# The first block of the dense layers: W_out split by ScalarE and VectorE, the block's low part by GpSimd, id stores counted apart from y stores

## What was changed

Four things change in `experts_and_dense`.

- The id stores count on a semaphore of their own, `ids_stored` (32 for a tile), and `y_stored` counts the y store alone (16 for a tile). In a tile VectorE waits for the former ahead of the copy of the scatter ids, for the latter ahead of its y copies.
- GpSimd no longer splits W_out. In block 0, which is taken out of the loop on ScalarE and VectorE (`peeled=1`), ScalarE casts one of twelve pieces of 512 columns after each square of the first twelve groups, and VectorE subtracts it after its own subtraction of the group. TensorE waits for the twelfth piece ahead of the output of block 0.
- The low part of block 0 (`yT[1]`) is made by GpSimd, where the split of W_out was. Those of the other blocks stay on VectorE.
- VectorE's waits for gathers and y stores move from ahead of block 0 to between the first group's square and its subtraction.

```diff

     x_scaled, xt_full, xt_hi, xt_lo = sem("x_scaled"), sem("xt_full"), sem("xt_hi"), sem("xt_lo")
     h_full, h_hi, h_lo = sem("h_full"), sem("h_hi"), sem("h_lo")
-    y_full, y_out, y_stored = sem("y_full"), sem("y_out"), sem("y_stored")
+    y_full, y_out = sem("y_full"), sem("y_out")
+    y_stored, ids_stored = sem("y_stored"), sem("ids_stored")
     gather_ready, scale_ready, scatter_ready = sem("gather_ready"), sem("scale_ready"), sem("scatter_ready")
     w_hi, w2_hi = sem("w_hi"), [sem(f"w2_hi{i}") for i in range(2)]
     W2_PIECE = HALF_W // 2
...
     o_full, o_copied, ids_loaded, ids_ready = sem("o_full"), sem("o_copied"), sem("ids_loaded"), sem("ids_ready2")
     stored = [sem(f"stored{i}") for i in range(2)]
     row_free = [sem(f"row_free{i}") for i in range(2)]
-    whi_ready = sem("whi_ready2")
+    w_out_hi, w_out_lo = sem("w_out_hi"), sem("w_out_lo")


     H_AHEAD, Y_AHEAD, S_AHEAD = 1, 1, 16
     R_AHEAD, G_AHEAD, O_AHEAD = BANKS, 2, 2
-    Y_STORES = 3 * 16
+    ID_STORES = 2 * 16
+    W_OUT_PIECES = 12
+    W_OUT_PIECE = 2 * HALF_W // W_OUT_PIECES
     PASSES = ((0, 0), (1, 0), (0, 1))
     M_TILES = N_TOK // DENSE
     SUBS = DENSE // P
...
             for b in range(2):
                 expert(b, E - 2 + b)

-    def all_blocks(eng, block):
-        with eng.Fori(0, M_TILES - 1) as m:
+    def all_blocks(eng, block, peeled=0):
+        for m in range(peeled):
+            block(m, False)
+        with eng.Fori(peeled, M_TILES - 1) as m:
             block(m, False)
         block(M_TILES - 1, True)

...
     @block.sync
     def _(sp):
         sp.sem_inc(y_stored, S_AHEAD)
+        sp.sem_inc(ids_stored, S_AHEAD)

         def prepare(b, e, t0):
             if isinstance(e, int):
...
             whole = SUB - 1
             sp.dma_start(id_dram[bass.ds(at, whole * P), :].rearrange("(i p) o -> p i o", p=P),
                          scatter_now[:, 0:whole].rearrange("p (i o) -> p i o", o=1),
-                         allow_slow_non_contiguous=True).then_inc(y_stored, 16)
-            sp.dma_start(id_dram[bass.ds(at + whole * P, PART_ROWS[whole]), :], scatter_now[0:PART_ROWS[whole], whole:]).then_inc(y_stored, 16)
+                         allow_slow_non_contiguous=True).then_inc(ids_stored, 16)
+            sp.dma_start(id_dram[bass.ds(at + whole * P, PART_ROWS[whole]), :], scatter_now[0:PART_ROWS[whole], whole:]).then_inc(ids_stored, 16)

         tiles(sp, tile, before=prepare, peeled=True)

-        sp.wait_ge(y_stored, S_AHEAD + tiles_of_all(sp) * Y_STORES)
+        sp.wait_ge(ids_stored, S_AHEAD + tiles_of_all(sp) * ID_STORES)
         sp.sem_inc(carrier, 1)
         sp.dma_start(out_ids[:], id_dram[0:N_TOK, :].rearrange("(n p) o -> p (n o)", p=P), allow_slow_non_contiguous=True).then_inc(ids_loaded, 16)
+
+
+        sp.wait_ge(y_stored, S_AHEAD + tiles_of_all(sp) * 16)
+        sp.sem_inc(carrier, 1)

         def load(m, last):
             if not last:
...
         pool.sem_inc(gathers_done, 1)


-        pool.wait_ge(y_full, n_tiles * KX + Y_AHEAD)
-        pool.sem_inc(carrier, 1)
-        for half in range(2):
-            cols = slice(half * HALF_W, (half + 1) * HALF_W)
-            pool.wait_ge(stage_loaded[half], 16 * (E + 2))
-            nc.gpsimd.tensor_copy(W[1][:, 0, cols], stage[:, cols]).then_inc(whi_ready, 1)
-            pool.wait_ge(whi_ready, half + 1)
-            nc.gpsimd.tensor_tensor(W[1][:, 1, cols], stage[:, cols], W[1][:, 0, cols].bitcast(F32),
-                                    ALU.subtract).then_inc(w_ready[half], PIECES[half])
+        pool.wait_ge(yt_hi, 1)
+        nc.gpsimd.tensor_tensor(yT[1][:], yb[:], yT[0][:].bitcast(F32), ALU.subtract).then_inc(yt_lo, 1)

         pool.wait_ge(ids_loaded, 16)

...
                         ins = pe.matmul(h_ps[f % BANKS][:], w_in_of[wp][:, f // NF1, k, f % NF1 * P:(f % NF1 + 1) * P], yT[yp][:, k, :],
                                         start=(k == 0 and i == 0), stop=(k == KX - 1 and i == 2))
                 ins.then_inc(h2_full, 1)
-            for half in range(2):
-                pe.wait_ge(w_ready[half], (E + 2) * PIECES[half])
+            pe.wait_ge(w_out_lo, W_OUT_PIECES)
             for s in range(SUBS):
                 pe.wait_ge(o_copied, m * SUBS + s + 1)
                 for f in range(NF2):
...


         needed = act.value_load(meta[0:1, 4 * E:4 * E + 1], min_val=1, max_val=MAX_TILES)
-        act.wait_ge(y_stored, S_AHEAD + needed * Y_STORES)
+        act.wait_ge(y_stored, S_AHEAD + needed * 16)
         act.sem_inc(carrier, 1)
         act.dma_start(yb[:], y_dram[:, 0:DENSE].rearrange("(k p) t -> p k t", p=P)).then_inc(y_loaded, 16)

...
                 if f == 0 and (last or not isinstance(m, int)):
                     act.wait_ge(o_copied, m * SUBS + O_AHEAD)
                 nc.scalar.activation(g[0][:, f, :], r[f % 2][:], ACT.Square).then_inc(g_hi, 1)
+
+                if isinstance(m, int) and m == 0 and f < W_OUT_PIECES:
+                    cols = slice(f * W_OUT_PIECE, (f + 1) * W_OUT_PIECE)
+                    act.wait_ge(stage_loaded[2 * f // W_OUT_PIECES], 16 * (E + 2))
+                    nc.scalar.copy(W[1][:, 0, cols], stage[:, cols]).then_inc(w_out_hi, 1)
             if not last:
                 y_hi(m + 1)

-        all_blocks(act, dense)
+        all_blocks(act, dense, peeled=1)

     @block.vector
     def _(dve):
...
                                                in1=h[0][:, f, :].bitcast(F32), op0=ALU.max, op1=ALU.subtract).then_inc(h_lo, 1)
             x_lo(g + 1, 0)

-            dve.wait_ge(y_stored, S_AHEAD + g * Y_STORES)
+            dve.wait_ge(ids_stored, S_AHEAD + g * ID_STORES)
             dve.sem_inc(carrier, 1)
             nc.vector.tensor_copy(scatter_now[:], scatter_ids[:, bass.ds(g * SUB, SUB)]).then_inc(scatter_ready, 1)
+            dve.wait_ge(y_stored, S_AHEAD + g * 16)
+            dve.sem_inc(carrier, 1)
             for c in range(KX):
                 dve.wait_ge(y_full, g * KX + c + 1 + Y_AHEAD)
                 nc.vector.tensor_copy(y_sb[:, c, :], y_ps[c % 2][:, 0:SLOTS]).then_inc(y_out, 1)
...
             dve.wait_ge(yt_hi, m + 1)
             nc.vector.tensor_tensor(yT[1][:], yb[:], yT[0][:].bitcast(F32), ALU.subtract).then_inc(yt_lo, 1)

-        y_lo(0)
-
-        dve.wait_ge(gathers_done, 1)
-        dve.wait_ge(y_stored, S_AHEAD + tiles_of_all(dve) * Y_STORES)
-        dve.sem_inc(carrier, 1)
+        n_tiles = tiles_of_all(dve)

         def dense(m, last):
             for f in range(NF2):
                 dve.wait_ge(g_hi, m * NF2 + f + 1)
                 nc.vector.tensor_tensor(r[f % 2][:], r[f % 2][:], r[f % 2][:], ALU.mult).then_inc(squared, 1)
                 dve.wait_ge(squared, m * NF2 + f + 1)
+                if isinstance(m, int) and m + f == 0:
+
+                    dve.wait_ge(gathers_done, 1)
+                    dve.wait_ge(y_stored, S_AHEAD + n_tiles * 16)
+                    dve.sem_inc(carrier, 1)
                 nc.vector.tensor_tensor(g[1][:, f, :], r[f % 2][:], g[0][:, f, :].bitcast(F32), ALU.subtract).then_inc(g_lo, 1)
+                if isinstance(m, int) and m == 0 and f < W_OUT_PIECES:
+                    cols = slice(f * W_OUT_PIECE, (f + 1) * W_OUT_PIECE)
+                    dve.wait_ge(w_out_hi, f + 1)
+                    nc.vector.tensor_tensor(W[1][:, 1, cols], stage[:, cols], W[1][:, 0, cols].bitcast(F32),
+                                            ALU.subtract).then_inc(w_out_lo, 1)
             for s in range(SUBS):
                 if s == 0 and not last:
                     y_lo(m + 1)
...
                 dve.wait_ge(row_free[s % 2], m * (SUBS // 2) + s // 2 + 1)
                 nc.vector.tensor_copy(orow[s % 2], y_ps[s % 2][:, 0:X]).then_inc(o_copied, 1)

-        all_blocks(dve, dense)
+        all_blocks(dve, dense, peeled=1)


 def program(nc, rkw, vs, gates, consts, w1, w2, w_in, w_out, x_dram, y_dram, id_dram, out):
```

## The computation

```python
x = attention(r, k, v, w, u)               # a linear attention with decay, to (3072, 384)
e_idx = argmax(x @ w_gate)                 # routing, 8 experts
for e in range(8):                         # experts, d = 384, f = 1024
    h = maximum(x[mask] @ w1[e], 0)
    out[mask] = gate * eom * (h @ w2[e])
h = out @ w_in                             # dense layers, 384 -> 2048
r = maximum(h, 0)
g = r * r
return g @ w_out                           # 2048 -> 384, for 3072 tokens
```

## Baseline

| | |
|---|---|
| median of 3 runs | 954.57 us (954.44 to 954.94) |
| profiled execution | 958.8 us, span 957.1 us |
| TensorE (PE) busy | 874.1 us, 91% of the span |
| VectorE (DVE) busy | 504.5 us, 53% |
| ScalarE (ACT) busy | 390.9 us, 41% |
| GpSimd (POOL) busy | 180.0 us, 19% |
| mean granted TensorE clock | 0.955 |

### Its profile

One profiled execution on the slowest core, in us unless ns is written; L12 is line 12 of the kernel. 1 busy time (PEld: TensorE's weight loads), 2 busy tenths in 40 slices (PEclk: granted clock), 3 DMA queues, 4 the chain that ended last, 5 costly groups with the idle time before them and its releaser, 6 DMA issues.

```text
span 957.1 us, 26235 instructions
## 1 busy us (share of the span) xinstructions
PE 874.1 (91%) x10730; PEld 795.4 (83%) x10731; DVE 504.5 (53%) x846; ACT 390.9 (41%) x698; POOL 180.0 (19%) x116
## 2 busy tenths in 40 slices
PE   4889999994269999999999879999999999999996
PEld 3779999993159999999999769989889889899895
DVE  6679999998953433344324383262360450541620
ACT  3457777776033433244324152161250440530610
POOL 0000000003454442535243720100001001001000
PEclk9899999998559999999999989999999999999998
DMA  7256666671414645664566501001001010000000
GB/s 279 97 188 231 245 237 236 236 267 25 133 56 144 148 95 184 156 164 93 155 159 163 118 5 42 25 0 49 16 0 49 16 33 25 8 8 25 1 9 25
DMA packets 45179, 99.17 MB, mean 104 GB/s; under 512 B 11904, under 2 KB 32032, under 8 KB 41184
## 3 DMA queue, kind: packets, MB, share of 16 engines
q1 hardware_dynamic: 40240, 86.02, 28.7%
q0 software_dynamic: 3936, 11.60, 4.3%
q10 hardware_dynamic: 976, 1.18, 0.4%
HBM read 83.84 MB, written 14.96 MB: 103 GB/s over the span
## 4 chain that ended last, share of the span: by engine, by line
PE 67%; DVE 1%; DMA 1%; issue 1%; ACT 0%; SPq 0%; POOL 0%; DVEq 0%; POOLq 0%; ACTq 0%
PE y_banks L1246 21%; PE h_ps L1235 20%; PE h_ps L1207 13%; PE y_banks L1220 13%; PE xt_ps L1188 1%; DVE relu L1386 1%; DMA sorted_ids<-scatter_now 1%; PE y_banks L1188 0%; POOL out L1164 0%; DVE xT L1332 0%; DVE g L1388 0%; ACT xT L1266 0%; DVE y_sb L1365 0%; ACT xg L1262 0%; ACT relu L1313 0%
## 5 line engine op out<-in xcount | busy, mean ns | idle before, releaser
L1235 PE MATMUL h_ps<-yT,W 128*128 128x512 f32 x864 | 207.3, 401 | 7.8 <-ACT relu L1313 5.4
L1235 PEld LDWEIGHTS h_ps<-yT,W 128*128 128x128 f32 x864 | 165.2, 191 | 48.5 <-ACT relu L1313 5.8
L1246 PE MATMUL y_banks<-W,g 128*128 128x384 f32 x1152 | 200.6, 334 | 0.0
L1246 PEld LDWEIGHTS y_banks<-W,g 128*128 128x128 f32 x1152 | 199.9, 188 | 0.6
L1313 ACT ACTIVATE relu<-h_ps 128x512 f32<-128x512 f32 x96 | 57.6, 600 | 256.6 <-PE h_ps L1235 243.4
L1207 PE MATMUL h_ps<-xT,W 128*128 128x448 f32 x576 | 122.9, 374 | 1.6 <-DVE xT L1332 1.6
L1220 PE MATMUL y_banks<-h,W 128*128 128x448 f32 x576 | 122.3, 369 | 0.0
L1207 PEld LDWEIGHTS h_ps<-xT,W 128*128 128x128 f32 x576 | 110.4, 192 | 12.7 <-issue 1.8
L1386 DVE TENSOR_TENSOR relu<-relu 128x512 f32<-128x512 f32 x96 | 74.3, 774 | 79.4 <-ACT g L1317 71.0
L1220 PEld LDWEIGHTS y_banks<-h,W 128*128 128x128 f32 x576 | 106.9, 188 | 10.0
L1394 DVE COPY stage<-y_banks 128x384 f32<-128x384 f32 x24 | 13.4, 558 | 164.8 <-PE y_banks L1246 164.8
(11 more groups left out here) (165 smaller groups left out, 1009.6 us busy)
## 6 DMA issues: line engine op xcount, KB each, us to landing
stage<-in_w SPq DMA_DIRECT2D x16, 1536.0 KB, 8.4
V<-in_vs SPq DMA_DIRECT2D x16, 1296.0 KB, 7.9
RK<-in_rkw SPq DMA_DIRECT2D x15, 1160.0 KB, 5.1
y_columns<-y_sb SPq DMA_DIRECT2D x8, 672.0 KB, 3.6
x_rows<-xs SPq DMA_DIRECT2D x32, 144.0 KB, 6.9
yb<-y_columns SPq DMA_DIRECT2D x5, 768.0 KB
stage<-in_w_in SPq DMA_DIRECT2D x2, 1536.0 KB, 9.8
stage<-in_w_out SPq DMA_DIRECT2D x2, 1536.0 KB, 11.8
```

Of the source, the lines that this page charges most:

```text
L1235: ins = pe.matmul(h_ps[f % BANKS][:], w_in_of[wp][:, f // NF1, k, f % NF1 * P:(f % NF1 + 1) * P], yT[yp][:, k, :], start=(k == 0 and i == ...
L1246: ins = pe.matmul(y_ps[s % 2][:, 0:X], g[gp][:, f, s * P:(s + 1) * P], w_out_of[wp][:, f, :], start=(f == 0 and i == 0), stop=(f == NF2 - ...
```

## Timing with the edit

New time over old: 0.9949, so faster.

| | before | after |
|---|---|---|
| median (15 runs each, side by side) | 955.32 us (950.47 to 960.07) | 951.26 us (945.48 to 954.29) |
| profiled execution | 958.8 us, span 957.1 | 951.01 us, span 949.3 |
| mean granted clock | 0.955 | 0.961 |

The ratio is 0.9949, with a 95% interval of 0.9926 to 0.9973: faster by 0.51%, 4.9 us by the ratio, against 4.3 us forecast. The measured median of 951.26 stands beside the forecast 950.3.

A forecast was written before the change was run, and what follows sets the result against it. TensorE, busy for 91% of the span, bounds the kernel. Second gap 5.4 us plus clock 2.3, less a 3.4 later start, gains 4.3: median from 954.57 to 950.3 us, 8-in-10 range 947.5 to 953.0.

The forecast's parts named there:

- its price: GpSimd's subtraction for block 0's low part: forecast 3.5 us, bounds 3.3 to 3.9, against 1.75 on VectorE.
- TensorE idle: TensorE's idle time between the last expert and block 0: forecast to grow from 2.46 to 5.9 us.
- clock: Time block 0's matmuls lose to the 1.2 GHz clock after idling: forecast 2.4 us, against 4.7 before.
- gap in the block: TensorE's second idle gap, after 63 matmuls of block 0: 5.37 us before, forecast to vanish.
- stretch: From the experts' end to block 0's first output matmul (L1246): 46.16 us before, 4.3 us forecast to be gained.
- The gathers hold GpSimd: GpSimd's subtraction stands behind four waits for the last look-ahead tile's gathers, so it begins at about 536.0.
- first rival: GpSimd is free earlier and subtracts from 530.7; no low clock, 12.0 us gained, 942.6 us; chance 0.04.
- W_out is hidden: Twelve casts on ScalarE and subtractions on VectorE fit TensorE's 2.10 us per group in block 0; cost nothing.
- break-even: Block 0's piece cost: TensorE first waits at 1.4 us each for cast and subtraction; third rival decides from about 1.8.
- third rival: ScalarE and VectorE bound block 0, pieces costing about 2.0 us each; 2.6 us slower, 957.2 us; chance 0.05.
- Two parents: The 5.37 us gap within block 0 comes from the id stores and GpSimd's W_out work; the change removes both.
- some 5 us: Cover over VectorE's moved waits: y store lands near 538.5 after about 3.4 us, group 0 not ready before 543.

The follow-up runs named there:

- e5: Changed kernel with each W_out cast and each W_out subtraction done twice; one run, 955.65 us against 955.38 for the kernel before; stretch 44.61 us.
- e1: Changed kernel with GpSimd's low-part subtraction ahead of its four gather waits instead of behind; ratio to the kernel before 0.9857, stretch 34.58 us.
- e3: Kernel before with only the ids counted apart and VectorE's waits moved behind the first square; ratio to before 1.0002, stretch 45.91 us.
- e8: e1 with VectorE also waiting for the id stores ahead of its first subtraction; ratio to the kernel before 0.9864, stretch 34.49 us.
- e4: Changed kernel with block 0's low part on VectorE, which waits for gathers and all stores ahead of block 0; ratio to before 0.9932, stretch 37.46 us.
- e7: Kernel before with only block 0's low part moved to GpSimd, behind its gather waits; ratio to before 1.0029, stretch 48.92 us.
- e2: Changed kernel with block 0's low part back on VectorE behind its last y copy; ratio to the kernel before 0.9915, stretch 37.70 us.

## Review

### Why the prediction was right

**The sum.** By its terms, in the profiled executions:

| term | forecast | measured |
|---|---|---|
| start of GpSimd's subtraction after the experts | 2.3 | 1.8 |
| its price | 3.5 | 3.42 |
| TensorE idle | 5.9 | 5.39 |
| clock | 2.4 | 2.4 |
| gap in the block | 0 | 0 |
| stretch | 41.9 | 41.43 |

The gain of 4.3 us was forecast for the stretch, which lost 4.7. The start, the price and TensorE's idle time came out 0.1 to 0.5 us below the forecast. The clock term was a choice between 2.1 and 3.1 worked out from two cases, and that it came out at 2.4 is partly luck: in e5, after 5.53 us of idle time, it was 1.8.

*The gathers hold GpSimd.* The wait was named by the trace of before, and e1 shows it by an order changed and nothing else. The first rival, 0.04 for the change as it was made, gives the right mechanism for e1: 12.0 us by its sum, 46.16 - 34.58 = 11.6 measured.

*The price.* 3.42 is half of e3's 6.83 to the hundredth, so no fixed part shows in an instruction of this length; beside the last expert it was 3.49 (e1) and 3.51 (e8). The 2 to 1 between the engines that the prediction takes from the Trainium skill (GPSIMD Engine Reference, section on performance versus the Vector engine) is 3.42 / 1.75 = 1.95 here.

*W_out is hidden.* A cast of 512 took 0.60 us (forecast 0.62), a subtraction 0.69, the third instruction of VectorE started 0.61 after the second. No TensorE wait came of it. The break-even given with the third rival was too generous, as e5 shows: not the relus but the last piece ends the cover first, 0.6 us above the price of a piece.

*Two parents.* This step of the reading was wrong in part. The prediction laid the gap to the id stores and to GpSimd's work, and said the change removes both. e3 and e4 separate them: without the ids' wait and with GpSimd's work the gap is 5.28 us; with the ids' wait and without the work it is 0. The chain of waits goes through the ids since VectorE's first square did stand behind them. But the buffers take that delay up, as e4 shows. What they could not take up were the instructions that ended with GpSimd's. The gain came out right all the same, since the change removes both.

*The y store.* The cover of "some 5 us" over VectorE's moved waits was wrong. It took the 3.4 us of the earlier trace rows, where three stores count on one semaphore, for the landing. In the changed kernel the last y store takes 9.1 us, as its row of the DMA issues says, and 9.7 in e1:

```profile
y_columns<-y_sb SPq DMA_DIRECT2D x1, 672.0 KB, 9.1
```

Issued at 531.59, it landed at 540.7, and VectorE's first square ended at 542.25: 1.6 us of cover, not 5. Why 9.1 is open. The last y store reads 3.4 and 3.9 us in the two kernels with one semaphore (before, e7) and 9.1 to 9.7 in the eight with two; but the seven y stores ahead of it read 3.8 us (median) in the changed kernel as well, with the same two semaphores, and the DMA engines had been all but still since 535 (share 0.02 in that slice, 0.00 in the next ones). e1 and e8 show that a wait of 5 to 6 us there stays hidden as well, so the term was still nothing.

### What to carry to other kernels

A wait at the end of the chain is a candidate, not a cause: in the chain stood an 8 us transfer whose removal gave nothing, while the instructions of another engine behind it made the whole gap. When a step is moved to an idle engine, read what stands ahead of it in that engine's program order; here four waits that the step had no need of cost 6.9 us, more than the whole change had gained. And when runs of one kernel scatter by 1%, measure a stretch between two events in each trace, and keep the medians for the verdict.

### What the runs showed of the hardware that I had not expected

Each of VectorE's squares and subtractions, with two inputs in SBUF, that ran into one of GpSimd's instructions ended about 0.55 us after it, a cast of one input (3.22 us) included, whether it began 2.3 or 6.7 us before that end (e3). VectorE's copy from PSUM in e1 was not held: it kept its 0.62 us beside GpSimd's subtraction, which ran to 527.53.

```profile
526.83 0.62 DVE L1372 COPY y_sb<-y_banks 128x448 f32<-128x448 f32 x1 [4.23 <-PE y_banks L1221]
```

The low clock's price did not follow the idle time alone: 1.4 us in e4, 1.6 in e2 and 1.7 before, all after 2.46 us of idle time, and 1.8 in e5 against 2.4 in the changed kernel after 5.5 and 5.4 us. After 0.87 us, in e1, the granted clock stayed at 1.00.
